# Gate and value products of a gated layer that take turns, matmul by matmul, between two PSUM banks

## The diff under test

The gate's and the value's matmuls of a block alternate. Each of the two sums keeps the order of its nine terms. The gate's last matmul comes as the 17th of the block's 18, where it came as the 9th; the value's stays the 18th. The waits stay the same.

```diff
-                    for t, (wh, wl), done in ((0, (WGH, WGL), s_g), (2, (WVH, WVL), s_v)):
-                        for d in range(DC):
-                            mm = product(bank[t + f % 2][:, :], (wh[:, d, cols], wl[:, d, cols]),
-                                         (XFH[:, d, :], XFL[:, d, :]), d == 0, d == DC - 1)
-                        mm.then_inc(done, 1)
+
+                    both = ((bank[f % 2][:, :], WGH, WGL, s_g), (bank[2 + f % 2][:, :], WVH, WVL, s_v))
+                    for n in range(3 * DC):
+                        d = n // 3
+                        for to, wh, wl, done in both:
+                            w_, x_ = ((wh, XFH), (wh, XFL), (wl, XFH))[n % 3]
+                            mm = pe.matmul(to, w_[:, d, cols], x_[:, d, :], start=(n == 0), stop=(n == 3 * DC - 1))
+                            if n == 3 * DC - 1:
+                                mm.then_inc(done, 1)
```

## The program it belongs to

```python
rms = np.sqrt(np.mean(x * x, axis=-1, keepdims=True) + 1e-06)
xn = x / rms * rms_g
g = xn @ w_gate
silu = g * (1.0 / (1.0 + np.exp(-g)))
val = xn @ w_val
return (silu * val @ w_out).astype(np.float32)
```

## The kernel as it stood

| What | Value |
|---|---|
| Median time | 964.39 us |
| Profiled execution: its own time, and its span | 963.97 us, 962.3 us |
| Granted clock of PE, mean of the span | 0.972 |
| PE busy over the span | 921.1 us (96%) |
| DVE, ACT busy over the span | 473.7 us (49%), 297.5 us (31%) |
| Share of the chain that ended last held by PE | 88% |
| One chunk: its 216 gate and value matmuls | 733.0 to 782.0 us, PE busy throughout, granted clock 1.00 |
| Same chunk: PE idle before its matmuls | none listed |
| Same chunk: start of `hf` of block 1 on DVE, released by the value's matmuls | 741.38 us |
| Same chunk: end of `hf` of block 6, start of `tt` of block 7 on DVE | 763.39 us, 766.90 us |
| Output matmuls (384 columns) in a row, from start to start | 0.173 us |

### Profiler output for the unedited kernel

How to read it: one execution, slowest core, us unless ns; L and a number is a source line. 1 busy time by engine, 2 the same in 40 slices (tenths; PEclk the granted TensorE clock), 3 DMA queues, 4 the chain that set the end, 5 groups by cost and what they waited for, 6 DMA issues and landing times.

```text
span 962.3 us, 15704 instructions
## 1 busy us (share of the span) xinstructions
PE 921.1 (96%) x5314; PEld 826.9 (86%) x5315; DVE 473.7 (49%) x917; ACT 297.5 (31%) x601; POOL 309.7 (32%) x260
## 2 busy tenths in 40 slices
PE   6999999949999999999959999999999999999998
PEld 6899999947888888888848898898899899889888
DVE  7578898863455545443333613622631631541450
ACT  1233443412232323232233314313423422422421
POOL 6367777740438627366640100100100000000000
PEclk9799999968999999999969999999999999999999
DMA  8256444436637717456630100100100010000000
GB/s 318 97 177 215 150 138 160 139 140 230 215 107 281 272 52 278 172 193 229 213 90 26 33 17 16 33 16 16 28 16 21 8 33 25 0 4 28 0 0 33
DMA packets 42151, 101.51 MB, mean 105 GB/s; under 512 B 4552, under 2 KB 24304, under 8 KB 42128
## 3 DMA queue, kind: packets, MB, share of 16 engines
q0 software_dynamic: 19408, 56.83, 17.0%
q1 hardware_dynamic: 18256, 38.29, 11.8%
q10 hardware_dynamic: 4464, 6.10, 1.8%
HBM read 83.31 MB, written 17.89 MB: 105 GB/s over the span
## 4 chain that ended last, share of the span: by engine, by line
PE 88%; DVE 5%; DMA 3%; issue 2%; POOL 1%; SPq 0%; ACT 0%; DVEq 0%; POOLq 0%; ACTq 0%
PE bank L979 19%; PE bank L981 19%; PE bank L980 19%; PE bank L1109 12%; PE bank L1077 3%; PE bank L1051 3%; PE bank L1116 3%; PE bank L1072 2%; PE bank L1074 2%; PE bank L1091 1%; PE bank L1020 1%; PE bank L1157 1%; DMA W_raw<-in_moe_w 1%; PE bank L1005 1%; PE bank L1013 1%
## 5 line engine op out<-in xcount | busy, mean ns | idle before, releaser
L979 PE MATMUL bank<-XFH,GU_high 128*128 128x512 f32 x432 | 168.9, 391 | 1.2 <-DVE XFL L941 1.2
L980 PE MATMUL bank<-XFL,GU_high 128*128 128x512 f32 x432 | 168.9, 391 | 0.0
L981 PE MATMUL bank<-XFH,GU_low 128*128 128x512 f32 x432 | 168.8, 391 | 0.0
L957 DVE TENSOR_TENSOR tt<-bank,hf 128x512 f32<-128x512 f32 x72 | 49.7, 691 | 142.5 <-ACT hf L641 142.5
L523 POOL DMA_INDIRECT YG<-y_sorted,yslot_u x24 | 23.2, 967 | 254.4 <-DVE Yn L934 248.6
L979 PE MATMUL bank<-WOH,HTH 128*128 128x384 f32 x288 | 98.5, 342 | 0.0
L979 PEld LDWEIGHTS bank<-XFH,GU_high 128*128 128x128 f32 x432 | 81.6, 189 | 18.5 <-DVE XFL L941 1.6
L981 PE MATMUL bank<-WOH,HTL 128*128 128x384 f32 x288 | 96.6, 335 | 0.0
L980 PE MATMUL bank<-WOL,HTH 128*128 128x384 f32 x288 | 96.3, 334 | 0.0
L981 PEld LDWEIGHTS bank<-XFH,GU_low 128*128 128x128 f32 x432 | 81.5, 189 | 17.1
L980 PEld LDWEIGHTS bank<-XFL,GU_high 128*128 128x128 f32 x432 | 81.5, 189 | 16.8
(11 more groups left out here) (200 smaller groups left out, 1829.6 us busy)
## 6 DMA issues: line engine op xcount, KB each, us to landing
tok<-in_rkv SPq DMA_DIRECT2D x26, 576.0 KB, 3.9
W_raw<-in_moe_w POOLq DMA_DIRECT2D x12, 768.0 KB, 11.8
W_high<-in_moe_w POOLq DMA_DIRECT2D x12, 768.0 KB, 12.8
Rt<-in_r_t SPq DMA_DIRECT2D x26, 256.0 KB, 4.2
W_raw<-in_moe_w POOLq DMA_DIRECT2D x6, 1024.0 KB, 6.7
W_high<-in_moe_w POOLq DMA_DIRECT2D x6, 1024.0 KB, 8.9
xr<-x_sorted SPq DMA_DIRECT2D x28, 192.0 KB, 3.3
y_sorted<-y_out ACTq DMA_DIRECT2D x27, 192.0 KB, 1.9
```

What stands on the lines that cost most here:

```text
L957: dve.tensor_tensor(tt[:, :], bank[f % 2][:, :], hf[:, f % 2, :], ALU.mult)\
L979: pe.matmul(dst, lh, rh, start=first, stop=False)
L980: pe.matmul(dst, lh, rl, start=False, stop=False)
L981: return pe.matmul(dst, ll, rh, start=False, stop=last)
```

## Timing with the edit

Run time went up by 0.84%.

The changed kernel takes 974.38 us (median of 4 runs, 972.36 to 975.11) against 964.27 us before (median of 4, 964.14 to 966.1). The ratio is 1.0084, with a 95% interval of 1.0048 to 1.0121: slower by 0.8%. The profiled execution took 975.11 us, with a span of 973.5 us against 962.3 us.

The account below looks back on a forecast made before the run. PE bounds the gated stage, idling nowhere, 49.0 us for 216 matmuls a chunk. Three stalls (0.7, 0.6, 0.2 to 0.3 us) make some 1.6 us a chunk, 9.6 us over six: 974.0 us, range 969.0 to 978.0.

Parts of the forecast that it names:

- The matmul rate does not depend on the bank: PE, gated stage: matmuls stay at 0.2268 us each; the step from gate's to value's bank is 0.23 us like others.
- The strongest way to no loss: Gated matmuls: alternating removes about 13.5 ns each, 17.5 us back, stalls grow to 3 us, about 965 us; faster 0.07, same 0.08.
- The chain still fits where no side work stands in it: Sigmoid to `hf`'s end: 2.5 us against a 4.08 us period, deadline two blocks on; fits except around next-chunk work.
- before block 4 (squares): PE waits for `hf` 2, delayed over ACT's squares (3.48 us cast to sigmoid): 0.6 us late, 0.7 with the restart.
- before block 7 (root): PE waits for `hf` 5, delayed over ACT's root (3.44 us cast to sigmoid): 0.6 us with the restart.
- before block 9 (rows on DVE): `tt` 7 starts after DVE's 3.5 us of rows; `hf` 7 ends at 771.2, wanted at 771.1: 0.2 to 0.3 us.
- the restart: PE resuming after a stall: raises the block 4 loss from 0.6 us late to 0.7.
- The restart of ACT after the root: ACT, from the cast at 754.35 to the sigmoid at 757.79 over the root: 3.44 us, used for the second stall.

## Afterwards

### Why the prediction was right

The main cause: the gate's sum is finished at the 17th of a block's 18 matmuls, not at the 9th. The chain of sigmoid, `tt`, `HTL` and `hf`, which frees the two banks for the block after next, so starts 1.8 us later and ends 1.6 us later, while it had only 1.2 us of slack where ACT squares the next chunk's rows or takes their root. PE, which idled nowhere in a chunk, now stalls three times in each. That made the chunk 50.40 us long in place of 49.00, 8.9 us over six chunks, of a measured difference of 10.1 us between the medians (964.27 and 974.38 us).

**The matmul rate does not depend on the bank.** The forecast read this from the one change of bank that the old order had in the middle of each block, where the distance of starts was 0.23 us as elsewhere. It held. With a change of bank at every matmul, and the gate done as early as before, a chunk took 49.00 us and the kernel 965.45 us against 965.34. The strongest way to no loss was that alternating would remove the fixed part of a matmul; it stayed where it was. (The forecast had this part as 13.5 ns. The two spacings it names, 0.2268 us at 512 columns and 0.173 at 384, give 11.6 ns on a straight line; nothing hangs on the difference.) The Trainium skill ("Perfetto Trace Analysis", Optimizing Tensor Performance, Matmuls) says that independent groups of matmuls should rotate through PSUM banks so that the reading of one overlaps the matmuls of the next. The traces agree, and show that the point is the overlap: the old order rotated group by group, and the sigmoid read the gate of block 1 from 6.36 us of the chunk on, while the value's matmuls ran until 8.2 us. Alternating within the groups makes both end together, and the overlap with the value's matmuls is lost.

**The chain still fits where no side work stands in it.** It held: with the squares left out and the root replaced by a function that needs no table load, the alternating kernel took 49.03 us a chunk and 966.4 us.

**The stalls and their sizes.** The forecast had 0.7 us before block 4 (squares), 0.6 before block 7 (root) and 0.2 to 0.3 before block 9 (rows on DVE), 1.6 us a chunk. The trace has 0.50, 0.51 and 0.25 us, and 1.40 us a chunk with the matmuls right behind each restart, which come a little later than usual (0.53, 0.57 and 0.31 us to the end of the next block). Leaving out the squares gave back 0.56 us a chunk (970.74 us), replacing the root by a function without a table load 0.86 us, both later stalls (968.6 us), and moving the rows by one block 0.33 us (972.38 us). The first two together make 1.42 us, the whole of it.

**Where the sizes were off.** The forecast let the sigmoid begin where `hf` had begun before, after the value's last matmul. But the gate is done one matmul earlier, and in the trace the sigmoid of block 1 starts 0.2 us sooner than that. The stall before block 4 was so taken as 0.2 us too long, and the one before block 7 as 0.1 us. That the gate's end counts matmul by matmul was shown by the orders that finish it at the 15th, 17th and 18th: 49.45, 50.40 and 50.82 us. Against that, the restart was taken as 0.1 us from `hf`'s end, and it is 0.05 us until the first matmul starts and 0.11 us more in the pair behind it.

**The sum hit closer than its terms.** 974.0 us was forecast and 974.38 us measured. That it came so close is luck. The stage gave 8.9 us where 9.6 were forecast. The rest lies ahead of the gated stage, which began 2.6 us later in the profiled execution, in code that both kernels share. In the traces of all kernels that start scatters between 504.4 and 507.6 us. Later medians of the kernel before, from more runs, are 964.96 to 965.34 us, and against those the loss is 9.0 to 9.4 us.

**The restart of ACT after the root.** The 3.44 us from cast to sigmoid over the root held two table loads of 1.28 us each, before as after. The Trainium skill ("ScalarE: Activation LUTs", What ACT_TABLE_LOAD costs) gives 1283 ns for the load and a further 1380 ns of drain. The trace agrees on the load and not on the drain: from the start of a load to the start of the next activation it is 1.30 us (764.28 to 765.58 us), so the measured 3.44 us was the figure to use.

### What to carry to other kernels

When two products share a block of a saturated TensorE, look at what each product's completion releases, not at which bank each matmul writes: finish first the one with the longer chain behind it. Before reordering, take the slack of that chain from the trace at every place where other work is put into it. Here a delay of 1.6 us was free at most of a chunk's twelve blocks and cost time at the three that side work had already made late. If the late order is wanted all the same, shortening the chain does as much as taking the side work of ACT out. With `hf` ahead of `HTL`, which made it shorter by 0.3 to 0.4 us a block, a chunk took 49.00 us and the kernel 965.58 us; with the side work out it was 49.03 and 966.4 us.

### What the runs showed of the hardware

A stalled TensorE pays twice: the wait, and a slower start behind it. Where PE had lost 0.4 us to a wait, the next two matmuls took 0.57 us in place of 0.45, and where the trace shows them singly, the first took 0.33 us in place of 0.23. In the trace the load of the weights begins only with the matmul that waited, at 756.90 us, where it otherwise runs under the matmul before; that this is the cause of the extra 0.1 us was not tested. Waits of 0.2 to 0.5 us left the granted clock at 1.00, and so did a wait of 1.57 us, with the squares done twice in the old order. With the squares done twice in the changed kernel, waits of 3.2 us were followed in five of six chunks, at once or within 1.5 us, by some 3.4 us at a granted clock near half (0.54 in the second chunk), which cost 1.6 us on top in each of those behind the first chunk.
